# ScalarE's order at the border of the last two pairs, and two casts moved to VectorE, in a pooled attention and channel mix kernel

### What is the reference?

```python
q_pool = q.reshape(B, H, S // 2, 2, D).mean(axis=3)          # q, k, v: 4 x 8 x 1152 x 64, float32
scores = scale * np.matmul(q_pool, k.transpose(0, 1, 3, 2))
scores = scores - np.max(scores, axis=-1, keepdims=True)
attn = np.exp(scores)
attn = attn / (np.sum(attn, axis=-1, keepdims=True) + 1e-09)
x = np.matmul(attn, v)                                       # then heads side by side: 4 x 576 x 512
mu, var = mean and variance of x over its last axis
xn = (x - mu) / np.sqrt(var + 1e-06) * g_ln
out = x + np.maximum(xn @ w_ch1, 0.0) @ w_ch2                # 512 -> 2048 -> 512
```

### What does the change do?

After the shifts of the last pair ScalarE no longer scales tile 2 and casts blocks B11 and B21; it goes on to the copy of the PV result and the copy of the row sums, and then scales tile 2. The two casts are made by VectorE, each ahead of its own subtraction.

```diff
                     elif kind == "PV" and n == 2 * (PAIRS - 2):
                         scale_tokens(0, 1)
-                    elif kind == "SH" and n == PAIRS - 1:
+                    elif kind == "Z" and n == PAIRS - 3:
                         scale_tokens(0, 2)
-                        tokens_hi(act, nc.scalar.copy, 0, B11)
-                        tokens_hi(act, nc.scalar.copy, 0, B21)
...
                     normalize(0, 4)
                     normalize(0, 5)
-                    tokens_lo(nc.vector, dve, 0, B11)
-                    tokens_lo(nc.vector, dve, 0, B21)
+                    for i in (B11, B21):
+                        tokens_hi(dve, nc.vector.tensor_copy, 0, i)
+                        tokens_lo(nc.vector, dve, 0, i)
```

### What does the profiler show before the change?

One profiled execution on the slowest core, in us unless ns is written; L12 is line 12 of the kernel. 1 busy time (PEld: TensorE's weight loads), 2 busy tenths in 40 slices (PEclk: granted clock), 3 DMA queues, 4 the chain that ended last, 5 costly groups with the idle time before them and its releaser, 6 DMA issues.

```text
span 779.8 us, 17108 instructions
## 1 busy us (share of the span) xinstructions
PE 767.7 (98%) x6333; PEld 641.2 (82%) x6333; DVE 636.8 (82%) x997; ACT 450.1 (58%) x1050; POOL 451.4 (58%) x357
## 2 busy tenths in 40 slices
PE   8999999999999999999999999999999999999998
PEld 6777777887777776778779988999989998999897
DVE  6887988888988889889797879988778888766655
ACT  4676678777778776787944455543355544333431
POOL 3799999999999999999895123311213431131100
PEclk9999999999999999999999999999999999999999
DMA  8676766676766686534412444133355121512212
GB/s 189 143 166 141 164 146 141 153 169 137 164 156 140 145 182 137 126 83 127 110 57 68 135 116 129 55 94 127 80 148 160 55 68 55 176 55 69 63 33 82
DMA packets 119122, 92.47 MB, mean 119 GB/s; under 512 B 78400, under 2 KB 100736, under 8 KB 115456
## 3 DMA queue, kind: packets, MB, share of 16 engines
q1 hardware_dynamic: 118880, 91.32, 47.5%
q10 hardware_dynamic: 160, 0.07, 0.0%
HBM read 78.09 MB, written 13.27 MB: 117 GB/s over the span
## 4 chain that ended last, share of the span: by engine, by line
PE 91%; DVE 5%; issue 2%; ACT 2%; POOL 0%; DVEq 0%; ACTq 0%; POOLq 0%
PE banks L1462 25%; PE banks L1451 21%; PE banks L841 15%; PE banks L830 15%; PE banks L774 5%; PE banks L828 4%; DVE pm L1182 2%; PE banks L1429 1%; PE banks L861 1%; DVE acc_end L1128 1%; PE banks L906 1%; PE banks L782 1%; ACT xg_a L344 0%; PE banks L792 0%; DVE kT L1157 0%
## 5 line engine op out<-in xcount | busy, mean ns | idle before, releaser
L672 POOL TENSOR_TENSOR acc<-acc,pT 128x576 f32<-128x576 f32 x160 | 237.8, 1486 | 23.5 <-POOL acc L672 0.9
L1462 PE MATMUL banks<-w2f,hT 128*128 128x512 f32 x858 | 211.0, 391 | 0.0
L1038 ACT ACTIVATE pT<-banks 128x576 f32<-128x576 f32 x288 | 172.3, 658 | 40.9 <-PE banks L828 35.9
L1182 DVE TENSOR_REDUCE pm<-banks 128x2 f32<-128x1024 f32 x128 | 153.3, 1222 | 39.2 <-PE banks L774 37.0
L1462 PEld LDWEIGHTS banks<-w2f,hT 128*128 128x128 f32 x858 | 159.8, 188 | 27.7
L830 PE MATMUL banks<-qT,kT 64*128 64x288 f32 x1728 | 163.2, 299 | 4.6 <-ACT zs L922 1.6
L830 PEld LDWEIGHTS banks<-qT,kT 64*128 64x128 f32 x1728 | 133.5, 184 | 20.7 <-DVE pm L1182 6.4
L1540 ACT ACTIVATE hT<-mid 128x384 fp32r<-128x384 f32 x88 | 46.2, 525 | 175.7 <-DVE mid L1607 175.1
L449 POOL TENSOR_TENSOR w_sums<-w_stage 128x256 f32<-128x256 f32 x22 | 18.7, 848 | 220.1 <-DMA w_stage<-in_moe_w_ch_dram 220.1
L841 PE MATMUL banks<-pT,vn 128*64 128x288 f32 x1152 | 146.0, 408 | 0.0
L1607 DVE TENSOR_TENSOR mid<-banks,mid 128x384 f32<-128x384 f32 x154 | 85.5, 555 | 53.5 <-PE banks L1451 49.1
(11 more groups left out here) (134 smaller groups left out, 921.9 us busy)
## 6 DMA issues: line engine op xcount, KB each, us to landing
q_in_rows<-in_q_dram SPq DMA_DIRECT2D x56, 284.0 KB, 4.9
k_in_rows<-in_k_dram SPq DMA_DIRECT2D x56, 284.0 KB, 5.2
w_stage<-in_moe_w_ch_dram SPq DMA_DIRECT2D x24, 512.0 KB, 4.5
w_stage<-in_moe_w_ch_dram SPq DMA_DIRECT2D x48, 256.0 KB, 2.7
vn<-in_v_dram SPq DMA_DIRECT2D x16, 576.0 KB, 4.8
tokens<-xn SPq DMA_DIRECT2D x18, 256.0 KB, 2.7
token_sums<-tokens SPq DMA_DIRECT2D x72, 64.0 KB, 2.6
out_dram<-x SPq DMA_DIRECT2D x15, 256.0 KB, 3.4
```

The source lines that it names most:

```text
L672: nc.gpsimd.tensor_tensor(total, pT[:, h % 2, 0] if kt == 1 else total, pT[:, h % 2, kt], ALU.add).then_inc(chained, 1)
L1038: nc.scalar.activation(pT[:, h % 2, kt], pair_banks("S", n)[:, :, 0:HW], ACT.Exp, scale=SCALE).then_inc(exp_done, 1)
L1182: nc.vector.tensor_reduce(pm[:, at // GROUPS, :, at % GROUPS], src, AX.X, ALU.max).then_inc(max_taken, 1)
L1462: last = nc.tensor.matmul(banks[:, k % 2 * (CT // 2) + kk], hT[:, k, a, tokens], w2f[:, (2 * u + k // 2) % 4, b], start=p == 0 and k < 2 a ...
```

### What were the times without the change?

| what | value |
|---|---|
| median of 3 runs | 780.42 us (780.36 to 780.91) |
| the profiled execution | 781.57 us, span 779.8 us |
| TensorE matmul busy | 767.7 us, 98% of the span |
| VectorE busy | 636.8 us, 82% |
| ScalarE busy | 450.1 us, 58% |
| GpSimd busy | 451.4 us, 58% |
| chain that ended last | PE 91%, DVE 5%, issue 2%, ACT 2% |
| granted TensorE clock | 9 tenths or more in all 40 slices |

### Did it help?

About level: a run takes 0.24% more time than it did.

The kernel with the change takes 782.73 us (median of 8 runs, 782.38 to 783.97) against 780.50 us (8 runs, 780.27 to 781.14) before: 2.2 us slower, ratio 1.0024 with a 95% interval of 1.0014 to 1.0033, which is 1.1 to 2.6 us. (The quotient of the two medians is 1.0029, inside that interval.) The profiled execution took 783.09 us, span 781.3 us; the granted TensorE clock is at its full level (mean 1.0), so the clock has no part in it.

The account below looks back on a forecast made before the run. ScalarE holds TensorE up at the pair border, then VectorE's order pins the mix: of about 1.3 us gained, 0.1 to 0.2 us is left. 780.42 less 0.15 gives 780.3 us, between 779.2 and 780.9.

Parts of the forecast that it names:

- TensorE's wait for the row sums vanishes, and the exponentials start earlier: Pair border: the 1.63 us wait nearly vanishes; score phase and values products end about 1.3 us earlier, 1.57 us at most.
- That gain is lost, because VectorE's order fixes when the first products of the mix start: Start of the mix: scaling of outputs still ends at 397.28 us, leaving TensorE about 0.9 us; the 408.99 us product stays pinned.
- The 0.1 to 0.2 us that the forecast let survive: After the mix product at 408.99 us: the part of TensorE's 1.3 us gain expected to be left.
- The casts cost VectorE nothing that counts: Ahead of tile 3's turn: two casts, about a microsecond each, fit into 5.01 us idle; the turn stays at 385.5 us.
- Casts and earlier adds slow each other by some tenths, to 780.9 us: Strongest way to a slower result: VectorE's pinned sequence slips by some tenths, giving 780.9 us; slower by over 0.2%: 0.04.

### Why was the prediction wrong?

The kernel became 2.2 us slower (782.73 against 780.50 us), while 780.3 us and no measurable change were forecast. The main cause: VectorE's two casts and the stretching of its instructions beside GpSimd's adds took 7.0 us more, where VectorE had only 5.0 us of idle time ahead of its turn of tile 3. All that stands behind them in VectorE's order slipped by 1.9 us, and TensorE with it. Starts below are counted from the start of VectorE's scalings of tiles 4 and 5 in each trace, as the traces reach this stretch at slightly different times.

- **TensorE's wait for the row sums vanishes, and the exponentials start earlier.** Right in kind. The wait of 1.63 us is gone, and the exponentials start 1.65 us earlier (0.22 us behind the scalings instead of 1.87). The gain was sized too small: the values products start 1.71 us earlier (10.10 instead of 11.81 us), against about 1.3 and at most 1.57 us forecast.
- **That gain is lost, because VectorE's order fixes when the first products of the mix start.** Right. With the casts left out altogether and ScalarE released as early, the kernel took 780.56 us (ratio 0.9995, 0.9986 to 1.0005). The first mix product came 1.34 us sooner than before, but a later one then waited 0.75 us for VectorE instead of 0.34, and came only 0.45 us sooner. The 0.1 to 0.2 us that the forecast let survive had no term behind it; at these sizes the runs can't show it.
- **The casts cost VectorE nothing that counts: about a microsecond each, within 5.01 us of idle time, so the turn of tile 3 stays where it is.** This is the step that failed. The casts took 1.79 and 1.78 us. More, the idle time was set against the casts alone: the two subtractions already there grew from 1.81 to 4.13 us in sum and the two scalings from 2.09 to 3.23 us. The turn began 1.93 us later (10.77 instead of 8.84 us), and the mix product that waits for VectorE 1.92 us later. With the casts moved but ScalarE's old order kept the kernel took 782.59 us, the whole loss; with the order changed but the casts on ScalarE it took 781.03 us at a ratio of 1.0001 (0.9992 to 1.0011).
- **Casts and earlier adds slow each other by some tenths, to 780.9 us.** The right mechanism, named as the way to the other side, with the wrong size. It was 3.5 us on the old instructions, and about 2.5 us more on the casts (3.57 instead of 1.11 us). With ScalarE held until the exponentials started as late as before, both casts fitted in, and the kernel took 780.73 us (ratio 0.9999, 0.9989 to 1.0008).

The profile before held the size. VectorE's subtractions for the weights, 128x256, took 3.56 us for two, or 1.78 us each, beside GpSimd's work from 404.81 us on, while the median of the same form over the kernel is 0.42 us; that row stood among those of the prediction and was read only for the absence of a pause. The two token subtractions took 0.94 and 0.95 us because both began (378.69 and 379.56 us) inside the 1.86 us in which GpSimd waited for the first exponential. The second ran on beside GpSimd's first add, and there it was the add that took 1.91 us instead of 1.43. Releasing ScalarE closed that gap: GpSimd's adds for the last pair started 1.53 us after the scalings instead of 3.21.

That GpSimd, and not the exponentials, is what VectorE meets was shown by holding GpSimd's adds alone: the casts took 0.55 and 0.56 us and the subtractions 0.96 us each, with the exponentials as early as ever. The Trainium skill, SBUF — State Buffer, "Who interferes with whom", says that a VectorE copy, cast or tensor_scalar (the scalings here) in a mode that uses two ports, or a VectorE instruction with two inputs in SBUF beside a GpSimd instruction that reads SBUF, needs the port pair that GpSimd uses too, and that whichever starts second is blocked until the first is through. The traces agree with it in what grew: both casts, both subtractions and the second scaling, by 1.1 to 1.25 us each, a little less than one GpSimd add of 1.43 us; the block transpose, which has one input, took 0.70 us before and after. The ports themselves show in no trace.

The traces explain 1.9 us; the medians lie 2.2 us apart, and the ratio's interval of 1.1 to 2.6 us can't tell the two. How much of the loss remains when GpSimd is held back isn't settled (ratio 1.0004, 0.9994 to 1.0013; in its trace the mix product that waits for VectorE still came 1.2 us later than before). Nor are a few tenths for ScalarE's new order excluded: in the trace with the order changed alone that product came 1.0 us later, though the times show no loss.

### What carries over to other kernels?

Before work is moved into an engine's idle time, ask what keeps that time idle and what will run beside it after the change; price it and the work already there by rows taken beside the same neighbour, not by rows taken beside an idle one. Releasing one engine earlier starts its consumers earlier, and these may meet a third engine that had just fitted into their pause. A wait of TensorE that is taken away is worth little or nothing when the next thing that it waits for is fixed by another engine's queue.

### What did the runs show of the hardware?

The same VectorE cast of 128x768 from SBUF to SBUF took 0.55 us with GpSimd idle and 1.79 us beside GpSimd's chain of adds; a subtraction with two SBUF inputs of that size took 0.96 and 2.07 us. Both sides pay: GpSimd's five adds in the first half of the last pair took 9.02 us with the change, against 7.65 us when they were held until VectorE was through. ScalarE's cast of that size took 0.83 to 0.85 us in all kernels, beside GpSimd's adds too (before the change two took 1.57 us from 376.40 us on, beside the add at 376.56 us). So alone VectorE is the quicker engine for it, and beside GpSimd it is less than half as quick.
